# Another order of copies, splits and loads in the first MLP of a linear attention and two-MLP kernel

### Which function is being tuned?

```python
def _moe_ref(x, w_in, w_out, alpha):          # first MLP
    h = x @ w_in
    g = np.maximum(h, 0.0) + alpha * np.minimum(h, 0.0)
    return (g @ w_out).astype(np.float32)

def _moe2_ref(x, w_in, w_out, a, b):          # second MLP
    h = x @ w_in
    P = a[0] + a[1] * h + a[2] * h**2 + a[3] * h**3
    Q = 1.0 + np.abs(b[0]) * np.abs(h) + np.abs(b[1]) * h**2
    return ((P / (Q + 1e-06)) @ w_out).astype(np.float32)

x = attention(q, k, v)      # decayed linear attention, 2 x 768 tokens, 8 heads of 64
x = _moe_ref(x, ...)        # 1536 tokens, model 512, inner 2048
x = _moe2_ref(x, ...)       # the same shapes
```

### Which lines change?

- The four banks of the products are turned by two: products M1 and M2 of pair 0 no longer use the banks in which tile 0's g lies.
- Tile 0's second products of blocks 14 and 15 are moved into pair 0, where in later pairs tile 1's stand. The split of tile 0's result (`x2_hi`, `x2_lo`) moves into pair 0 too, and the waits follow.
- Within each pair `copy_product(i, 3)`, the copy of M3's bank, goes ahead of `rectify(i, 1)` on ScalarE. On VectorE `add(i, 4)` and `add(i, 5)` go ahead of the g split and the late split.
- The weight sums of pair 0 and their split are made one block earlier.
- SyncE issues `load_w2(0)`, `load_w2(1)` and the first four `load_g2` inside the last pair, behind `keep_late(14)`, instead of behind `keep_late(15)`, after the last pair.

```diff
         def m_bank(i, slot):
-            return banks[4 + (5 * i + slot) % 4][:, :]
+            return banks[4 + (5 * i + slot + 2) % 4][:, :]
...
                 keep_late(2 * i)
+                if i == NP - 1:
+                    load_w2(0)
+                    load_w2(1)
+                    for f in range(4):
+                        load_g2(f)
...
                 keep_late(2 * i + 1)
                 if i + 1 < NP:
                     load_late_raw(2 * i + 3)
-            load_w2(0)
-            load_w2(1)
-            for f in range(4):
-                load_g2(f)
             keep_g2(NP - 1, 1)
...
             def g1_hi(j):
                 act.wait_ge(g1_made, 4 * (j // 2) + j % 2 + 1)
-                if j < 2:
+                if j == 0:
+                    act.wait_ge(g0_free, NF - 1)
+                elif j == 1:
                     act.wait_ge(tile_done[0], KC)
...
-                elif f == 13:
+                elif f == 12:
                     wc_hi(0)
-            for m in range(KC):
-                x2_hi(0, m)
             for i in range(NP):
                 copy_product(i, 0)
...
                 g1_hi(2 * i)
                 late_hi_part(2 * i)
+                copy_product(i, 3)
+                if i == 0:
+                    for m in range(KC):
+                        x2_hi(0, m)
                 rectify(i, 1)
-                copy_product(i, 3)
                 rectify(i, 2)
...
-                elif f == 12:
+                elif f == 11:
                     w_sums(0)
-            for m in range(KC):
-                x2_lo(0, m)
...
                 leaky(i, 0)
+                add(i, 4)
                 g1_lo(2 * i)
+                add(i, 5)
                 late_lo_part(2 * i)
-                add(i, 4)
+                if i == 0:
+                    for m in range(KC):
+                        x2_lo(0, m)
                 leaky(i, 1)
-                add(i, 5)
                 leaky(i, 2)
...
-            for f in range(NF):
+            for f in range(NF - 2):
                 if f + LAG < NF:
                     l1_first(f + LAG)
                 tile0_second(f)
             pe.wait_ge(xc_lo_ready, 7)
+            pe.wait_ge(h1_read, NF)
             for i in range(NP):
                 for m in (M1, M2, M4, M7):
+                    if i == 0 and m == M4:
+                        pe.wait_ge(g0_lo_ready, NF)
                     product(i, m)
-                if i > 0:
+                if i == 0:
+                    tile0_second(NF - 2)
+                else:
                     tile1_second(2 * i - 2)
                 product(i, M5)
                 product(i, M3)
-                if i > 0:
+                if i == 0:
+                    tile0_second(NF - 1)
+                else:
                     tile1_second(2 * i - 1)
                 product(i, M6)
```

### Where does the old version spend its time?

How to read it: one execution, slowest core, us unless ns; L and a number is a source line. 1 busy time by engine, 2 the same in 40 slices (tenths; PEclk the granted TensorE clock), 3 DMA queues, 4 the chain that set the end, 5 groups by cost and what they waited for, 6 DMA issues and landing times.

```text
span 600.3 us, 8657 instructions
## 1 busy us (share of the span) xinstructions
PE 572.9 (95%) x3079; PEld 472.0 (79%) x3079; DVE 360.4 (60%) x509; ACT 375.1 (62%) x656; POOL 283.7 (47%) x223
## 2 busy tenths in 40 slices
PE   7999999999699999998699999999999999999997
PEld 6888788888477777777588888888888888888886
DVE  4664798754667777765444665455565554655454
ACT  3544444333666667554444888777787787688874
POOL 0042766532333322230000486767676677577763
PEclk9999999999799999999799999999999999999999
DMA  9998332311344445543778920000100000100002
GB/s 186 223 237 165 109 106 90 102 37 54 120 130 150 141 161 175 176 140 124 193 201 263 355 90 1 1 1 1 68 2 1 0 1 0 70 2 0 1 0 71
DMA packets 81158, 59.25 MB, mean 99 GB/s; under 512 B 42592, under 2 KB 67424, under 8 KB 81120
## 3 DMA queue, kind: packets, MB, share of 16 engines
q1 hardware_dynamic: 68496, 55.61, 31.9%
q10 hardware_dynamic: 12624, 3.15, 2.9%
HBM read 43.02 MB, written 15.73 MB: 98 GB/s over the span
## 4 chain that ended last, share of the span: by engine, by line
PE 75%; DVE 9%; ACT 8%; issue 4%; DMA 2%; SPq 0%; ACTq 0%; DVEq 0%
PE bank L1340 21%; PE bank L1217 15%; PE bank L1201 10%; PE bank L1203 10%; PE bank L1202 10%; DVE w_parts L905 2%; PE bank L1148 2%; PE bank L1188 2%; PE bank L1137 2%; DVE g_lo L899 2%; PE bank L1260 2%; DVE x_top L887 2%; ACT x_top L598 1%; ACT x_sum L598 1%; DVE x_sum L887 1%
## 5 line engine op out<-in xcount | busy, mean ns | idle before, releaser
L1217 PE MATMUL bank<-g_hi,w_out 128*128 128x512 f32 x384 | 124.8, 393 | 6.4 <-DVE g_lo L917 6.4
L1099 POOL TENSOR_TENSOR upper<-upper,hsq 128x512 f32<-128x512 f32 x48 | 62.2, 1296 | 113.1 <-ACT upper L701 113.1
L1340 PE MATMUL bank<-w_out,g_hi 128*128 128x512 f32 x376 | 115.7, 389 | 0.0
L1201 PE MATMUL bank<-x_hi,w_in 128*128 128x512 f32 (+1 forms) x256 | 99.9, 390 | 0.1
L1203 PE MATMUL bank<-x_hi,w_in 128*128 128x512 f32 (+1 forms) x256 | 99.6, 389 | 0.0
L1202 PE MATMUL bank<-x_lo,w_in 128*128 128x512 f32 (+1 forms) x256 | 99.6, 389 | 0.0
L970 DVE SCALAR_TENSOR_TENSOR bank<-bank,guess 128x512 f32<-128x512 f32 (+1 forms) x49 | 33.7, 689 | 108.5 <-ACT guess L711 108.5
L1217 PEld LDWEIGHTS bank<-g_hi,w_out 128*128 128x128 f32 x384 | 73.1, 190 | 22.1 <-issue 6.8
L1340 PEld LDWEIGHTS bank<-w_out,g_hi 128*128 128x128 f32 x376 | 70.6, 188 | 14.5
L1111 POOL TENSOR_TENSOR g_lo<-g,g_hi 128x512 fp32r<-128x512 f32 x47 | 60.8, 1294 | 35.3 <-ACT g_hi L648 35.3
L1217 PE MATMUL bank<-g_lo,w_out 128*128 128x512 f32 x192 | 75.4, 393 | 0.0
(11 more groups left out here) (128 smaller groups left out, 1039.6 us busy)
## 6 DMA issues: line engine op xcount, KB each, us to landing
staged<-in_moe_w_in SPq DMA_DIRECT2D x48, 256.0 KB, 3.5
staged<-in_moe_w_out SPq DMA_DIRECT2D x32, 256.0 KB, 3.2
kept_w<-w_parts SPq DMA_DIRECT2D x16, 512.0 KB, 2.9
w_out<-kept_w SPq DMA_DIRECT2D x16, 512.0 KB, 5.8
raw_k<-in_k ACTq DMA_DIRECT2D x12, 256.0 KB, 5.5
raw_q<-in_q SPq DMA_DIRECT2D x12, 256.0 KB, 5.8
vt<-in_v SPq DMA_DIRECT2D x12, 256.0 KB, 6.4
out<-staged SPq DMA_DIRECT2D x11, 256.0 KB, 2.2
```

The costliest lines, as they stand in the source:

```text
L1099: pool.tensor_tensor(upper[:, f % 2, :], upper[:, f % 2, :], hsq[:, :], ALU.mult).then_inc(p_half, 1)
L1201: nc.tensor.matmul(ps, hi, xh, start=kc == 0, stop=False)
L1217: last = nc.tensor.matmul(ps[m][:, :], w_out[:, out_slot(f), a_, m * P:(m + 1) * P], (g_hi, g_lo)[c_][:, parts, :], start=start and n == 0 ...
L1340: last = nc.tensor.matmul(out_ps[m][:, :], lhsT, rhs, start=f == 0 and i == 0, stop=(close or f == NF - 1) and i == 2)
```

### What were the times without the change?

| | |
|---|---|
| median of 3 runs | 602.08 us |
| profiled execution, its time / its span | 602.27 us / 600.3 us |
| TensorE (PE) busy | 572.9 us (95%) |
| ScalarE (ACT) busy | 375.1 us (62%) |
| VectorE (DVE) busy | 360.4 us (60%) |
| GpSimd (POOL) busy | 283.7 us (47%) |
| mean granted TensorE clock | 0.989 |
| the chain that ended last: PE / DVE / ACT / issue / DMA | 75% / 9% / 8% / 4% / 2% |

### What was predicted before the run?

The prediction took TensorE, busy 95% of the span, to bound the kernel. Gains of 13.9 + 5.4 + 4 = 23.3 us, less 1 us for new short waits, gave 579.8 us, range 577.3 to 583.5.

### What happened to the run time?

Run time went down by 4.2%.

The changed kernel takes 576.67 us (median of 4 runs, 576.28 to 577.63) against 602.09 us: ratio 0.9583, 95% interval 0.9564 to 0.9602. The profiled execution's span falls from 600.3 to 574.8 us, by 25.5 us.

What follows compares the result with a forecast made beforehand.

Steps and rivals of the forecast that it cites:

- the first term of the sum: Pairs of the first MLP: TensorE's waits at M6 for the copy of M3's bank all go, 13.9 us.
- the 1 us taken off for new waits: On TensorE: 1 us subtracted from the expected gain of 23.3 us for new short waits.
- the sum of 22.3 us: Whole kernel: the gain forecast from M6's waits, the kept g and the clock, after 1 us is taken off.
- TensorE bounds the kernel, and what it stands still is what the change acts on: TensorE, 140 to 300 us: busy 95% of the span, standing still for two releasers, 20.3 us, both acted on.
- M6 waits for a copy that stands behind a rectifying; with the copy first all 13.9 us go: ScalarE in the pairs: copied first, M3's bank is ready within the 2.7 us of second products, so 13.9 us go.
- In pair 0 the second products play that part: Pair 0: tile 0's last two second products fill the time of the copy, where 5.6 us were waited.
- The kept g comes 5.4 us earlier, about 1 us of wait stays: Before tile 2: asked for earlier, the kept g cuts the 6.4 us wait by about 5.4 us.
- Half clock, 2 us each time: Behind each of two long TensorE waits: a stretch at granted clock near 0.6 goes, 4 us together.
- The danger named there: In seven pairs: late split's store lands later, delaying the next first copy; TensorE loses 24.5 us, 603 us; slower 0.03.

### Why was the prediction right in direction and too small?

**The main cause.** In the pairs of the first MLP the pace was set by a chain of VectorE and ScalarE that closes on itself once a pair and takes 16.74 us, while TensorE's matmuls of a pair take 15.0 us. (A pair's products run in the order M1, M2, M4, M7, M5, M3, M6; the late split is VectorE's share of splitting the second MLP's w_out.) In the kernel before, the chain that ended last runs from one pair's add 5 to the next pair's, 16.73 us, without a matmul in it (start us, us, what):

```profile
211.23 0.69 DVE x_top L887
...
223.71 1.77 DVE w_parts L905
225.48 0.61 DVE x_sum L887
...
226.65 0.62 ACT x_sum L598
...
227.96 0.69 DVE x_sum L887
```

The late split (223.71) holds add 4 (225.48), add 4 the rectifying (226.65), and the rectifying holds both the leaky step with add 5 (227.96) behind it and the copy of M3's bank, for which M6 waits until 227.80 us. The change puts adds 4 and 5 ahead of the g split and the late split on VectorE, and the copy ahead of the rectifying on ScalarE. A pair then takes 14.96 us, and no product waits. With both orders put back the kernel takes 590.3 us instead of 576.67, and the waits are back at a distance of 16.74 us. Two further terms come from asking for the kept g earlier (582.9 us with that undone) and from the turned banks with tile 0's last second products and split inside pair 0 (580.1 us with these undone together).

**The step that failed: the first term of the sum, 13.9 us for M6's waits.** The prediction took the rows of waits as their whole price. From start to start of the matmuls the seven waits and what follows six of them cost 15.7 us. With the 1 us taken off for new waits, of which none came, that is 2.8 of the 3.2 us by which the sum of 22.3 us fell short of the 25.5 us measured between the spans. The reason given for the term failed too, as the copy's place alone does not take the waits away.

**"TensorE bounds the kernel, and what it stands still is what the change acts on": right for the gain, not for the pace of the pairs.** TensorE's waits in the stretch fall from 20.3 to 1.1 us, and its share of the chain that ended last rises from 75% to 96%. Before the change, though, a pair took the 16.74 us of the other two engines' chain and not TensorE's 15.0.

**"M6 waits for a copy that stands behind a rectifying; with the copy first all 13.9 us go": right in the outcome, wrong in the reason.** The waits did all go. But the copy's place on ScalarE is only half of it. With the copy ahead of the rectifying and only VectorE's adds put back behind the splits, the kernel takes 591.3 us: M6 no longer waits, M7 does, and the pair is still 16.75 us long. With VectorE's adds ahead and only ScalarE's copy behind the rectifying, it takes 586.4 us. The prediction read the releaser of the wait, an instruction, where a chain with a length of its own stood behind it. That the whole change did not move the wait to another product came from VectorE's reordering, which the prediction did not price. In this its outcome was luck.

**Why that term was too small.** The rows of waits gave 13.9 us; from start to start of the matmuls the seven waits cost 5.79 + 9.21 = 15.00 us, and there were 0.66 us behind six of them. A row counts from the end of the matmul ahead, 0.39 us after its start, but in a running stretch the next one starts after 0.227 us. So each wait costs 0.16 us more than its row, and 0.11 us more after the restart. With both orders put back, rows of waits 10.2 us larger stood against a span 12.3 us larger.

**"In pair 0 the second products play that part": a smaller part than was said.** With tile 0's second products and split ahead of pair 0 again, and the banks as before, pair 0 waits 1.7 us and a later product 0.5 us, at full clock, and the kernel takes 580.1 us. Of the 8.2 us lost in pair 0 before, 2.0 come back, and 0.9 us in the two pairs behind it; the other 6 us are the new order's.

**"The kept g comes 5.4 us earlier, about 1 us of wait stays": right.** It is asked for 5.2 us ahead of the end of tile 1's work, and the wait is 1.1 us. From start to start, with what follows the restart, the whole brought 8.48 - 1.57 = 6.9 us, of which 1.9 us had been half clock, so 5.0 us are the wait's.

**"Half clock, 2 us each time": right, slightly low.** The two stretches had cost 2.36 and 1.93 us.

**"1 us off for new short waits": not needed.** No product of the changed kernel waits. The danger named there is real: the late split's store does hold back ScalarE's next late part and with it the next pair's first copy. With only ScalarE's order put back, M7 waits for that copy in six pairs, which costs TensorE 6.1 us. In the whole change ScalarE waits for the store seven times, 1.8 us at most, and still has the copy done in time.

The sum was 22.3 us. The waits were 1.8 us larger, the clock 0.3, the reserve of 1 us was not drawn, distances under 0.30 us and pair 0's earlier start gave 0.6, and the term of the kept g was 0.4 smaller: within rounding the 25.5 us of the spans.

### What carries over to other kernels?

If a wait comes back once a round at a fixed distance that is longer than the engine's work of a round, look for a chain through the other engines that closes on itself after that distance, and shorten that chain; moving only the one instruction that the wait named handed the wait to another product here. Price waits of TensorE from start to start of its matmuls. Ask for data as soon as its buffer allows, not where its use stands in the program.

### What was not expected of the hardware?

After waits of nearly the same length the granted clock fell in two kernels and stayed in a third. In the kernel before with VectorE's order alone new, a wait of 2.77 us was followed by six matmuls that took 2.93 us:

```profile
156.40 2.93 PE L1260 MATMUL bank<-xc,wc_even 128*128 128x512 f32 x6 [2.77 <-ACT x_sum L588]
```

With only ScalarE's order put back, 2.83 us of wait ahead of tile 2 were also followed by matmuls 0.43 us apart. In the kernel with both orders put back, 2.97 us of wait were followed by six at full clock, in 1.66 us:

```profile
172.80 1.66 PE L1265 MATMUL bank<-xc,wc_odd_end 128*128 128x512 f32 x6 [2.97 <-ACT x_top L589]
```

All waits of 5 us and more (5.6, 6.4, 5.2, 6.6 us) were followed by half clock, those of 1.7 us and less never, in the stretch from 130 to 345 us of each kernel. What decides between 2.77 and 2.97 us no run here shows. At half clock, the 1.2 GHz level, the matmuls start 0.43 us apart. The Trainium skill, "TensorE: Matmul & The Clock Gate", Part 1, gives 426.7 ns for 512 columns when the array is cold, and the trace agrees; its 215.7 ns for the warm array is less than the 227 ns seen here, where each matmul comes with a weight load of its own; whether that is the reason no run shows.

The late split, the same instruction each time, took 0.68 to 0.69 us where no GpSimd instruction was running at its start, and up to 1.78 us where GpSimd was subtracting. In the kernel before, in the changed one and in the one with only VectorE's adds put back, each of the 21 splits that began during a GpSimd instruction ended 0.55 us after that instruction's recorded end: one that began at 205.03 us lasted 1.77 us, beside a GpSimd instruction that ended at 206.25 us. So the length hangs on when the split begins: the first late split of a pair took 0.71 to 1.06 us in pairs 0 to 5 of the changed kernel, and 1.74 to 1.78 us in the same pairs before. That is a part of the chain's 16.74 us. The Trainium skill, "Trainium Architecture — The Big Picture", section "What this means for kernel authors", says that VectorE and GpSimd share a port pair under an exclusive lock. The durations fit that, but no run here took GpSimd's work away to show it.
